# Fourier folds on VectorE: eight instructions of 1536 elements a partition, or sixteen of 768

### Which function is being tuned?

```python
X = np.fft.fft(np.fft.fft(x, axis=1), axis=2).real     # x: (8, 3072, 256) float32
x = X.reshape(24576, 256)
# layer 1: expert = argmax(x @ w_gate), weighted by its softmax share
# layer 2: expert = argmax(normalised x @ normalised emb.T / tau), weighted likewise
# each: out = gate * (relu(x @ w1[e]) @ w2[e])          # 256 -> 1024 -> 256
```

### What was edited?

Each fold is written as two instructions of 768 elements a partition, in the same place of VectorE's program. Both halves together read and write what the one instruction did. The semaphore `fold` still rises once for each fold, with the second half.

```diff
-                    v.tensor_tensor(sides[:, odd, h].rearrange("p s (c d) -> p (s c) d", d=P), xin[:, h, :, 1:P + 1],
-                                    xin[:, h, :, D - 1:P - 1:-1], ALU.subtract if odd else ALU.add).then_inc(sm["fold"], 1)
+                    for s in range(2):
+                        xs = xin[:, h, s * NC:(s + 1) * NC]
+                        last = v.tensor_tensor(sides[:, odd, h, s].rearrange("p (c d) -> p c d", d=P), xs[:, :, 1:P + 1],
+                                               xs[:, :, D - 1:P - 1:-1], ALU.subtract if odd else ALU.add)
+                    last.then_inc(sm["fold"], 1)
                 elif i < 6:
                     odd = i - 4
                     dve.wait_ge(sm["fold"], 8 * b + 3 + odd)
-                    v.tensor_tensor(sides[:, odd, :, 0], sides[:, odd, :, 0], sides[:, odd, :, 1],
-                                    ALU.subtract if odd else ALU.add).then_inc(sm["fold"], 1)
+                    for h in range(2):
+                        last = v.tensor_tensor(sides[:, odd, h, 0], sides[:, odd, h, 0], sides[:, odd, h, 1],
+                                               ALU.subtract if odd else ALU.add)
+                    last.then_inc(sm["fold"], 1)
                 else:
                     j = i - 6
                     dve.wait_ge(sm["fold"], 8 * b + 6)
-                    v.tensor_tensor(folds[:, 2 * j:2 * j + 2].rearrange("p q c d -> p q (c d)"), sides[:, :, 0, 0],
-                                    sides[:, :, 1, 0], ALU.subtract if j else ALU.add).then_inc(sm["fold"], 1)
+                    for q in range(2):
+                        last = v.tensor_tensor(folds[:, 2 * j + q].rearrange("p c d -> p (c d)"), sides[:, q, 0, 0],
+                                               sides[:, q, 1, 0], ALU.subtract if j else ALU.add)
+                    last.then_inc(sm["fold"], 1)
```

### What did one profiled run look like?

How to read it: one execution, slowest core, us unless ns; L and a number is a source line. 1 busy time by engine, 2 the same in 40 slices (tenths; PEclk the granted TensorE clock), 3 DMA queues, 4 the chain that set the end, 5 groups by cost and what they waited for, 6 DMA issues and landing times. The chain is left out here.

```text
span 2786.7 us, 79268 instructions
## 1 busy us (share of the span) xinstructions
PE 2592.2 (93%) x21956; PEld 2246.2 (81%) x21957; DVE 1634.3 (59%) x5417; ACT 1138.8 (41%) x2732; POOL 758.5 (27%) x715
## 2 busy tenths in 40 slices
PE   7878748999999999999999949999999999999997
PEld 4555547888888888888888838888888888888886
DVE  6877565777787877777878723333333333333332
ACT  1545553545454544454555413333333333333332
POOL 0688751222222222222222201111111111111111
PEclk9888758999999999999999979999999999999999
DMA  7454662222222222222221351111111111111110
GB/s 294 167 174 146 235 195 74 77 75 79 78 79 74 76 73 76 76 79 78 78 73 61 138 202 49 46 50 45 49 47 45 49 49 45 51 45 49 46 45 18
DMA packets 97770, 243.12 MB, mean 87 GB/s; under 512 B 17469, under 2 KB 40009, under 8 KB 90960
## 3 DMA queue, kind: packets, MB, share of 16 engines
q1 hardware_dynamic: 66400, 163.59, 18.7%
q0 software_dynamic: 29040, 75.94, 7.6%
q10 hardware_dynamic: 2176, 2.11, 0.3%
HBM read 144.14 MB, written 101.24 MB: 88 GB/s over the span
## 5 line engine op out<-in xcount | busy, mean ns | idle before, releaser
L1416 PE MATMUL m_y_ps<-wall,m_h 128*128 x9888 | 1131.9, 275 | 7.1 <-ACT m_h L1482 3.4
L1392 PE MATMUL m_h_ps<-m_xT,wall 128*128 128x256 f16 x9888 | 1117.5, 273 | 6.7 <-issue 3.4
L1416 PEld LDWEIGHTS m_y_ps<-wall,m_h 128*128 128x128 f16 x9888 | 961.4, 98 | 141.7 <-issue 12.6
L1392 PEld LDWEIGHTS m_h_ps<-m_xT,wall 128*128 x9888 | 968.6, 98 | 123.3 <-issue 7.9
L1482 ACT ACTIVATE m_h<-m_h_ps 128x512 f16<-128x512 f32 x824 | 484.6, 598 | 869.2 <-PE m_h_ps L1392 866.6
L1589 DVE SCALAR_TENSOR_TENSOR m_h<-m_h_ps,m_h 128x512 f16<-128x512 f32 x824 | 550.7, 689 | 377.4 <-ACT m_h L1482 362.1
L1765 POOL DMA_INDIRECT rows<-m_xout,m_dest x206 | 233.8, 1135 | 848.0 <-DVE m_xout L1673 814.6
L1765 POOL DMA_INDIRECT out<-m_xout,m_dest x206 | 200.3, 973 | 964.9 <-ACT m_xout L1490 931.5
L526 POOL DMA_INDIRECT rows<-rowbuf,dest x192 | 244.7, 1274 | 138.4 <-ACT rowbuf L569 89.0
L1501 ACT ACTIVATE m_sq<-m_y_ps 128x256 f32<-128x256 f32 x206 | 77.0, 379 | 358.1 <-PE m_y_ps L1416 358.1
L1490 ACT ACTIVATE m_xout<-m_y_ps,m_sc 128x256 f32<-128x256 f32 x412 | 172.2, 471 | 115.6 <-DVE m_sc L1625 104.5
(11 more groups left out here) (221 smaller groups left out, 1737.9 us busy)
## 6 DMA issues: line engine op xcount, KB each, us to landing
m_xin<-rows SPq DMA_DIRECT2D x206, 258.0 KB, 2.6
wall<-in_x_fold SPq DMA_DIRECT2D x16, 1536.0 KB, 8.0
m_wf<-in_moe_w SPq DMA_DIRECT2D x32, 512.0 KB, 5.5
w_parts<-m_wparts SPq DMA_DIRECT2D x16, 1024.0 KB, 8.8
wall<-w_parts SPq DMA_DIRECT2D x16, 1024.0 KB, 14.6
wall<-in_moe_w SPq DMA_DIRECT2D x28, 512.0 KB, 7.1
w2t<-in_w_turned SPq DMA_DIRECT2D x16, 512.0 KB, 4.3
rows<-m_xout,m_dest POOLq DMA_INDIRECT x206, 3.0
```

The lines of the kernel that those rows point to most:

```text
L1392: last = t.matmul(h_ps[:, f // 2, f % 2, :], w[:, wp, c, f * P:(f + 1) * P], xT[:, par, xp, c, :], start=(n == 0), stop=(n == 3 * KC - 1))
L1416: last = t.matmul(y_ps[:, r, 0:cols], h[:, par, hp, f, r * P:(r + 1) * P], w[:, wp, f, 0:cols], start=(n == 0), stop=(n == 3 * FC - 1))
```

### How long did it take before?

| | us |
|---|---|
| median of three runs | 2789.58 |
| the profiled execution, its own time | 2788.53 |
| its span in the profile | 2786.7 |
| TensorE busy | 2592.2 (93% of the span) |
| VectorE busy | 1634.3 (59%) |
| ScalarE busy | 1138.8 (41%) |
| GpSimd busy | 758.5 (27%) |

### Did it help?

The edit hardly moved the run time (-0.37%).

| | before | after |
|---|---|---|
| median us | 2791.26 (six runs, 2789.18 to 2793.29) | 2780.38 (six runs, 2779.62 to 2784.51) |
| ratio | | 0.9963, 95% interval 0.9950 to 0.9976 |
| profiled execution: own time, span | 2788.53, 2786.7 | 2784.51, 2782.7 |
| VectorE busy | 1634.3 | 1640.9 |
| GpSimd busy | 758.5 | 738.1 |

The kernel became 10.9 us faster, where about 1 us slower had been forecast. The profiled execution of after is the slowest of its six, so its span shows less of the gain (4.0 us) than the medians do.

What follows compares the result with a forecast made beforehand. It took the effect to be bounded by the folds' VectorE cost in the Fourier stage and whether VectorE sets the pace. The first batch's 0.5 us plus some of 0.2 us per batch made 1 to 1.5: 2790.8 us, range 2787.5 to 2795.0.

Steps and rivals of the forecast that it cites:

- A pair of halves costs VectorE 0.07 us more than a whole fold, 4.2 us in all.: Fourier stage, VectorE: a pair takes about 1820 ns in place of 1754, 0.53 us a batch, 4.2 us for 64 folds.
- The first batch's folds push everything behind them by up to 0.5 us.: Start of the Fourier stage: the first batch's eight folds stand before TensorE's first Fourier work and add up to 0.5 us.
- Nothing is removed: Folds on VectorE: the same elements pass, and each semaphore rises once, later by 0.07 us.
- VectorE's waits for TensorE and ScalarE swallow the added time, so the batch keeps its length.: Steady batch: waits of 2.10 and 3.91 us swallow 0.35 us; 0.2 us from folds 4 to 6 is mostly hidden.
- The strongest other way was slower.: Halves don't overlap, all 64 folds lie on a VectorE-TensorE loop: 9 us, 2799 us; slower by over 0.2% had chance 0.07.

### Why was the prediction wrong?

The main cause of the outcome is a wait that the prediction left out. Each fold reads two operands from SBUF and holds up GpSimd's indirect DMA (the scatter of the rows) until the fold's instruction ends. GpSimd set the pace of the steady Fourier batches: from 131.30 to 317.90 us it was never idle for more than 0.31 us. Halving the instruction halves the longest hold: the 192 scatters took 224.2 us in place of 244.7, and the kernel 2780.38 us in place of 2791.26.

- *A pair of halves costs VectorE 0.07 us more than a whole fold, 4.2 us in all.* Right: 1.82 us against 1.75, a half 953 ns against 950.
- *The first batch's folds push everything behind them by up to 0.5 us.* Right in kind: VectorE's first routing step began at 74.37 us in place of 73.61, 0.76 us later, of which 0.22 us were there already when the first fold began.
- *"Nothing is removed".* This is the step that failed. It looked at VectorE's own instructions alone, and put the effect of a fold on another engine at nothing. The folds added 39.0 us to the time of the scatters before and 18.8 after.
- *VectorE's waits for TensorE and ScalarE swallow the added time, so the batch keeps its length.* The change doesn't show the added time by itself. With all folds cut into 1408 and 128 elements, the same added time, the Fourier stage ended at 422.09 us against 424.00, so it isn't seen as a loss there, though the folds' added time on the scatters had also gone from 39.0 to 33.4 us; with one-operand folds, where GpSimd doesn't, halving made that stage 4.15 us longer. What failed is that the waits were taken as fixed. The 3.91 us wait for ScalarE's evictions in a steady batch was itself the end of a chain from GpSimd: scatter, free row buffer, ScalarE, `ab`. It was 1.48 us after, and ScalarE's wait for row buffers went from 50.0 to 38.8 us. The page before had the hint: a mean of 1274 ns for scatters whose undisturbed time is 973, and GpSimd idle only 0.30 us at a time through a batch.
- *The strongest other way was slower.* The forecast looked for surprises only on the slow side.

What was tested: with whole folds that read one operand the kernel took 2769.94 us and the scatters 1077 ns, with no change in the folds' length, and the Fourier stage was 18.5 us shorter. With these folds halved it was slower again, 2775.86 us, so halving has no gain of its own. That it is the second operand and not the kind of instruction is seen in the kernel before: a scatter begun inside a `scalar_tensor_tensor` with two SBUF operands was held (2.80 us), and 201 begun inside one with an operand in PSUM were not (at most 0.99 us). With every fold in two instructions of 1408 and 128 elements, the same number of instructions as the change, the kernel took 2793.15 us and its ratio to before is 1.0003 (0.9994 to 1.0013). The change run beside it took 2782.04 us.

The Trainium skill's page "SBUF — State Buffer", section "Who interferes with whom", says that a VectorE instruction with two SBUF inputs contends with a GpSimd instruction that reads SBUF, and that a `tensor_reduce` doesn't on trn2. This case's traces agree on both: a scatter begun inside a two-operand fold took 2.44 us, one begun inside a reduce of the same length 0.97. The same section reports a probe in which `tensor_tensor` didn't stall a DMA, and infers as the reason that writing descriptors needs only the write interface. For the indirect DMA here the measurement says otherwise, and decides: 2.44 us in place of 0.97.

Three things are left. The profiled executions of the change took 4.0 and 6.1 us less than that of before, and the medians of its two series 10.9 and 9.6 us less; where the executions without a profile won the rest isn't shown. With only half of the folds in two instructions (the feature folds, or the other four) the kernel took 2801.14 and 2798.79 us, slower than before. The time that the folds added to the scatters was still 35.3 and 33.4 us, since scatters then met the folds that stayed whole in other places, and the first expert layer, whose code is the same, took 1228.8 and 1226.9 us in place of 1216.7. The change itself pays 1.9 us there, which the prediction had at nothing. The cause of that is open. And the Fourier stage gained 6.9 and 8.7 us in two profiles where the scatters' added time fell by 20 to 21 us, since GpSimd then waits for ScalarE and no longer sets the pace alone: over 120 scatters of the steady batches the added time fell by 15.2 us, GpSimd's idle time rose by 8.9, and the stretch became 6.3 us shorter.

### What carries over to other kernels?

Where GpSimd issues indirect DMAs, compare their mean with their shortest time; if it is longer, look which VectorE instruction with two SBUF operands runs when they begin. If GpSimd is never idle in that stage, shorter such instructions or ones with only one SBUF operand can gain more than they cost, up to the point where another engine sets the pace; here they did (10.9 and 23.0 us). Try it on all of them: half of them halved gave nothing here.

### What did the runs show of the hardware?

- A scatter that begins while a fold reads two operands from SBUF ends 0.84 to 0.85 us after that instruction's end, in 39 of the 42 held scatters before. The other three ended 1.04 to 1.32 us after it. A scatter that begins up to 0.2 us before the fold, or with it, takes its plain 0.97 us (scatters at 235.07 and 138.76, folds at 235.30 and 138.75 us, before). The fold isn't slowed.
- VectorE's `tensor_reduce` (1.76 us) and its additions with one operand in PSUM don't hold a scatter up: those at 223.51 and 182.15 us before, begun inside such instructions (from 222.28 and 182.00 us), took 0.97 us.
- Two operands aren't the only case. Three scatters that met a `tensor_scalar` which reads 2048 float32 elements from SBUF and writes float16 took 1.38 to 1.59 us before.
- The first expert layer, whose own code was the same, took up to 12.2 us more, of 1217, when folds of the stage ahead of it were rewritten. The cause is open.
